# Reordering loads and GpSimd work at the two ends of an attention stage, with two MLP blocks inside its last pair

### Which function is being tuned?

```python
scores = scale * np.matmul(q, k.transpose(0, 1, 3, 2))
cum = np.cumsum(np.log(np.clip(f, 0.0001, 1.0)), axis=-1)
scores = np.where(causal, -1e9, scores + cum[:, :, :, None] - cum[:, :, None, :])
attn = np.exp(scores - scores.max(-1, keepdims=True))
attn = attn / (attn.sum(-1, keepdims=True) + 1e-09)
x = (attn @ v)                      # heads side by side: 2304 x 512
h = x @ w_in; x = np.maximum(0.01 * h, h) @ w_out
h = x @ w2_in; e = np.exp(h - h.max(-1, keepdims=True))
solu = h * e / (e.sum(-1, keepdims=True) + 1e-09)
out = layer_norm(solu) * g_ln @ w2_out
```

### What does the change do?

- SyncE loads the second pair's first queries and keys ahead of the first pair's values; in every pair the decay row is loaded first. The first two blocks of w_in and w_out are issued ahead of the store of the last pair but one's reciprocals.
- GpSimd splits the second pair's first queries and keys ahead of the first values. In the later pairs it splits queries and keys ahead of the MLP input work. In the last pair it does the last piece of MLP input and the first w_in block ahead of the last head's values.
- TensorE computes hidden blocks 0 and 1 in steps 7 and 9 of the last pair, block 2 between the last two weighings; in chunk 1 the hidden blocks run two ahead of the projections.
- VectorE splits the first w_out block in the last step of the last pair, where the reciprocal was; the reciprocal comes after that step. The first block's `slope` and `leaky` go ahead of the last head's read-outs.
- Banks and some buffers move so that these can overlap.

```diff
@@ SyncE, before the first pair
-            load_v(0, 0, True)
             sp.wait_ge(gate_dma, 32)
             load_decay(0, 1, True)
+            load_qk(1, 0, False)
+            load_v(0, 0, True)
             load_v(0, 1, True)
-            load_qk(1, 0, False)
@@ SyncE, pair(hp)
                 for hh in range(2):
+                    load_decay(hp + 1, hh, False)
                     if not (known and 2 * hp + hh + 3 >= HEADS):
                         load_qk(hp + 1 + hh, 1 - hh, False)
                     if hh == 0 and not (known and hp == 0):
                         put_rinv(hp - 1)
                     load_v(hp + 1, hh, False)
-                    load_decay(hp + 1, hh, False)
@@ SyncE, after the last pair
-            put_rinv(PAIRS - 2)
...
-            for n in range(WIN_AHEAD):
+            for n in range(2):
                 load_win(n)
-                if n < 2:
-                    load_wout(n)
+                load_wout(n)
+            put_rinv(PAIRS - 2)
+            for n in range(2, WIN_AHEAD):
+                load_win(n)
             put_rinv(PAIRS - 1)
@@ GpSimd, pair(hp)
                 for hh in range(2):
+                    if known and hp == PAIRS - 1 and hh == 1:
+                        split_first(KD - 1)
+                        split_win(0)
+                    if known and hp == 0 and hh == 0:
+                        split_qk(1, 0, False)
                     split_v(hp, hh, known and hp == 0)
+                    if not (known and (hp == PAIRS - 1 or (hp == 0 and hh == 0))):
+                        split_qk(hp + 1, hh, False)
                     if known and hh == 1 and NORM_PAIR <= hp < NORM_PAIR + KD:
                         normalise_first(hp - NORM_PAIR)
-                    if known and hh == 1 and SPLIT_PAIR <= hp < SPLIT_PAIR + KD:
+                    if known and hh == 1 and SPLIT_PAIR <= hp < PAIRS - 1:
                         split_first(hp - SPLIT_PAIR)
-                    if not (known and hp == PAIRS - 1):
-                        split_qk(hp + 1, hh, False)
@@ ScalarE, after the last pair
+            slope(0, 0, True)
             copy_low(PAIRS - 1, 1, 0)
             copy_low(PAIRS - 1, 1, 1)
@@ VectorE, pair(hp, first, last)
-                    if k == STEPS - 1:
+                    if k == STEPS - 1 and not last:
                         reciprocal(hp)
+                    if k == STEPS - 1 and last:
+                        split_wout(0)
@@ VectorE, after the last pair
+            reciprocal(PAIRS - 1)
             combine(PAIRS - 1, 0, 1)
             combine(PAIRS - 1, 1, 0)
+            leaky(0, 0, True)
             combine(PAIRS - 1, 1, 1)
@@ TensorE, pair(hp, first, last)
-                    if last and k == STEPS - 1:
-                        hidden(0, 0, 0, True)
+                    if last and k in (STEPS - 3, STEPS - 1):
+                        hidden(0, 0, (k - STEPS + 3) // 2, True)
@@ TensorE, after the last pair
             for j in range(EARLY_KEYS):
                 weigh(PAIRS - 1, 1, 0, j)
-            hidden(0, 0, 1, True)
+            hidden(0, 0, 2, True)
             for j in range(QB):
                 weigh(PAIRS - 1, 1, 1, j)
@@ TensorE, first MLP
-            hidden(0, 0, 2, True)
             for n in range(NF):
                 if n + 3 < NF:
                     hidden(0, 0, n + 3, True)
                 if n < NF - 1:
                     project(0, n, True)
             pe.wait_ge(wout_lo, NF)
-            for cn in range(1, CHUNKS):
+            hidden(1, 1, 0, False)
+            project(0, NF - 1, False)
+            hidden(1, 1, 1, False)
+            for n in range(NF):
+                if n + 2 < NF:
+                    hidden(1, 1, n + 2, False)
+                if n < NF - 1:
+                    project(1, n, False)
+            for cn in range(2, CHUNKS):
                 chunk(cn, cn % 2, False)
```

More of the change, by code:

```diff
@@ L110, in mlp_attention_kernel @@
         woutl = place("woutl", [P, NF, DM], F32R)
-        gh = [place(f"gh{p}", [P, CH], F32R) for p in range(2)]
-        gl = [place(f"gl{p}", [P, CH], F32R) for p in range(2)]
+        gh = [None, None]
+        gl = [None, None]
+        for p in (1, 0):
+            gh[p] = place(f"gh{p}", [P, CH], F32R)
+            gl[p] = place(f"gl{p}", [P, CH], F32R)
         slope_h = place("slope_h", [P, CH], F32)
@@ L128, in mlp_attention_kernel @@
         pt_late = NF - -(-QB * S // 512)
+        o_low = place("o_low", [D, S], F32, a)
         pth = [place("pth0", [P, QB, S], F32R, a), place("pth1", [P, QB, S], F32R, [win_at[0] + 2048 * pt_late])]
         ptl = [place("ptl0", [P, QB, S], F32R, a), place("ptl1", [P, QB, S], F32R, [winl_at[0] + 2048 * pt_late])]
-        o_low = place("o_low", [D, S], F32, a)
         negmax = place("negmax", [P, 16], F32, a)
@@ L157, in mlp_attention_kernel @@
         c = [late]
+        st = [place(f"st{p}", [P, 32], F32, c) for p in range(STATS)]
         g_row = place("g_row", [P, FF2], F32, c)
@@ L168, in mlp_attention_kernel @@
         o_t = [place(f"o_t{p}", [P, DM], F32, c) for p in range(2)]
-        st = [place(f"st{p}", [P, 32], F32, c) for p in range(STATS)]
         assert c[0] <= top[0]
@@ L302, in mlp_attention_kernel @@
         SPLIT_PAIR = NORM_PAIR + KD
-        assert SPLIT_PAIR + KD <= PAIRS
+        assert SPLIT_PAIR + KD == PAIRS
         PV_COLS = ((0, 2 * P), (2 * P, S))
@@ L333, in hidden_bank @@
         def hidden_bank(n):
-            return (n + 2) % 4
+            return n % 4
         def tile_banks(t):
-            return ((2, 3), (0, 1), (4, 5))[t % LEAD]
+            return ((0, 1), (2, 3), (4, 5))[t % LEAD]
         def tile_bank_pair(t):
@@ L580, in split_first, with split_piece, split_win @@
                                         ).then_inc(xs_lo, 1)
+            def split_piece(raw, hi, lo, hi_sem, lo_sem, n):
+                nc.gpsimd.tensor_scalar(hi, raw, 1.0, 1.0, ALU.mult, ALU.mult).then_inc(hi_sem, 1)
+                pool.wait_ge(hi_sem, n + 1)
+                nc.gpsimd.tensor_tensor(lo, raw, f32(hi), ALU.subtract).then_inc(lo_sem, 1)
+            def split_win(n):
+                if n == pt_late:
+                    pool.wait_ge(pv_done, 2 * HEADS)
+                pool.wait_ge(win_dma[n % 2], 16 * (n // 2) + 16)
+                split_piece(win_raw[n % 2][:], winh[:, n, :, :].rearrange("p k f -> p (k f)"),
+                            winl[:, n, :, :].rearrange("p k f -> p (k f)"), win_hi, win_lo, n)
             def pair(hp):
@@ L603, in _ @@
                 pair(hp)
[L605 to L615, removed]
+            for n in range(1, NF):
+                split_win(n)
             for cn in range(1, CHUNKS):
@@ L722, in _ @@
             pair(PAIRS - 1, False, True)
-            copy_low(PAIRS - 1, 1, 0)
-            copy_low(PAIRS - 1, 1, 1)
             def slope(cn, n, first):
@@ L731, in slope @@
                 nc.scalar.activation(slope_h[:], bank[:, hidden_bank(n), 0:CH], ACT.Copy, scale=SLOPE).then_inc(h_slope, 1)
+            slope(0, 0, True)
+            copy_low(PAIRS - 1, 1, 0)
+            copy_low(PAIRS - 1, 1, 1)
             def tile_hi(t, p):
@@ L746, in chunk @@
                 for n in range(NF):
-                    slope(cn, n, first)
+                    if not (first and n == 0):
+                        slope(cn, n, first)
                     if n == 0 and not first:
@@ L920, in reciprocal, with split_wout @@
                 nc.vector.transpose(rinv_t[:], rinv[:]).then_inc(rinv_turned, 1)
+            def split_wout(n):
+                dve.wait_ge(wout_dma[n % 2], 16 * (n // 2) + 16)
+                nc.vector.tensor_copy(wouth[:, n, :], wout_raw[n % 2][:]).then_inc(wout_hi, 1)
+                dve.wait_ge(wout_hi, n + 1)
+                nc.vector.tensor_tensor(woutl[:, n, :], wout_raw[n % 2][:], f32(wouth[:, n, :]), ALU.subtract
+                                        ).then_inc(wout_lo, 1)
             def pair(hp, first, last):
@@ L973, in leaky @@
                 nc.vector.tensor_tensor(gl[n % 2][:], g32[:], f32(gh[n % 2][:]), ALU.subtract).then_inc(g_lo, 1)
+            leaky(0, 0, True)
+            combine(PAIRS - 1, 1, 1)
             def store_dve(cn):
@@ L982, in chunk @@
                 for n in range(NF):
-                    if first:
+                    if first and n > 0:
                         split_wout(n)
-                    leaky(cn, n, first)
+                    if not (first and n == 0):
+                        leaky(cn, n, first)
                     if n == 0 and not first:
@@ L1140, in hidden @@
                     pe.wait_ge(h_act, s - 3)
-                elif n == 0:
-                    pe.wait_ge(sc_read, STEPS * PAIRS)
+                elif n < 3:
+                    pe.wait_ge(sc_read, STEPS * PAIRS - 2 + n)
                 o = bank[:, hidden_bank(n), 0:CH]
```

### What does the profiler show before the change?

One profiled execution on the slowest core, in us unless ns is written; L12 is line 12 of the kernel. 1 busy time (PEld: TensorE's weight loads), 2 busy tenths in 40 slices (PEclk: granted clock), 3 DMA queues, 4 the chain that ended last, 5 costly groups with the idle time before them and its releaser, 6 DMA issues.

```text
span 827.3 us, 14809 instructions
## 1 busy us (share of the span) xinstructions
PE 804.9 (97%) x4652; PEld 738.6 (89%) x4652; DVE 541.0 (65%) x1224; ACT 374.9 (45%) x853; POOL 288.1 (35%) x304
## 2 busy tenths in 40 slices
PE   5999999999999999999999999999999999999998
PEld 4888888888899999999999999999998888888886
DVE  6699899998779943443443444344446888888872
ACT  6799999999711211111111111111115566666643
POOL 5778888999755310010010002000445211111100
PEclk9899999999999999999999999999999999999999
DMA  7656667665354300010010020000131334333341
GB/s 174 149 145 167 169 172 180 156 155 151 99 150 145 99 16 1 1 39 1 1 39 1 1 48 17 0 1 1 44 135 39 115 122 135 134 128 131 128 140 51
DMA packets 63852, 74.06 MB, mean 90 GB/s; under 512 B 25856, under 2 KB 46976, under 8 KB 63808
## 3 DMA queue, kind: packets, MB, share of 16 engines
q1 hardware_dynamic: 63808, 73.48, 32.2%
HBM read 59.61 MB, written 13.84 MB: 89 GB/s over the span
## 4 chain that ended last, share of the span: by engine, by line
PE 86%; POOL 4%; issue 4%; DVE 3%; ACT 2%; DMA 1%; DVEq 0%; SPq 0%; ACTq 0%; POOLq 0%
PE bank L1146 23%; PE bank L1211 15%; PE bank L1252 11%; PE bank L1274 8%; PE bank L1215 8%; PE bank L1128 6%; PE bank L1104 5%; PE bank L1277 4%; PE bank L1091 3%; PE bank L1087 3%; DMA wout_raw<-in_w_out 1%; PE bank L1090 1%; DVE ptl L882 1%; POOL k_ll L540 1%; POOL q_hl L543 1%
## 5 line engine op out<-in xcount | busy, mean ns | idle before, releaser
L731 ACT ACTIVATE slope_h<-bank 128x384 f32<-128x384 f32 x96 | 47.2, 492 | 318.2 <-PE bank L1146 277.0
L967 DVE TENSOR_TENSOR g<-bank,slope_h 128x384 f32<-128x384 f32 x96 | 53.4, 556 | 187.7 <-ACT slope_h L731 187.7
L1211 PE MATMUL bank<-gh,wouth 128*128 128x384 f32 x384 | 128.6, 335 | 1.2 <-DVE gh L971 0.8
L1146 PE MATMUL bank<-xh,winh 128*128 128x384 f32 x384 | 128.5, 335 | 0.2 <-POOL winl L608 0.2
L1211 PE MATMUL bank<-gh,woutl 128*128 128x384 f32 x384 | 128.3, 334 | 0.0
L1146 PE MATMUL bank<-xl,winh 128*128 128x384 f32 x384 | 128.3, 334 | 0.0
L1146 PE MATMUL bank<-xh,winl 128*128 128x384 f32 x384 | 128.3, 334 | 0.0
L673 ACT ACTIVATE sc<-sc,negmax 128x128 f32<-128x128 f32 (+4 forms) x160 | 95.7, 598 | 7.8 <-DVE negmax L876 7.4
L564 POOL TENSOR_TENSOR xT<-xT,xl 128x384 f32<-128x384 f32 x20 | 21.5, 1107 | 207.1 <-DMA xl<-rinv_scratch 207.1
L876 DVE CUSTOM_DVE_ANT_0 sc<-bank,dec 128x128 f32<-128x128 f32 (+4 forms) x160 | 86.1, 538 | 10.2 <-PE bank L1091 5.9
L882 DVE TENSOR_TENSOR ptl<-bank,pth 128x128 fp32r<-128x128 f32 (+4 forms) x160 | 77.8, 486 | 13.8 <-ACT pth L682 8.3
(11 more groups left out here) (111 smaller groups left out, 1704.0 us busy)
## 6 DMA issues: line engine op xcount, KB each, us to landing
qk_raw<-in_qkT SPq DMA_DIRECT2D x64, 288.0 KB, 4.2
dec<-cum_scratch SPq DMA_DIRECT2D x31, 288.0 KB, 3.6
y_scratch<-yq SPq DMA_DIRECT2D x17, 512.0 KB, 2.6
yT<-y_scratch SPq DMA_DIRECT2D x68, 128.0 KB, 2.6
win_raw<-in_w_in SPq DMA_DIRECT2D x24, 256.0 KB, 3.0
wout_raw<-in_w_out SPq DMA_DIRECT2D x18, 256.0 KB, 2.7
out_x<-o_t SPq DMA_DIRECT2D x18, 256.0 KB, 2.9
v_raw<-in_v SPq DMA_DIRECT2D x32, 128.0 KB, 2.9
```

The source lines that it names most:

```text
L1146: last = mm(o, w[:, n, k, :], x[:, k, :], start=(m == 0), stop=(m == len(passes) - 1))
L1211: mm(bank[:, 4 + k, 0:CH], w[:, n, P * k:P * k + P], gh[n % 2][:], start=(n == 0 and w is wouth), stop=False)
```

### What were the times without the change?

| | |
|---|---|
| median of three runs | 829.66 us |
| the profiled execution's own time | 829.14 us |
| its span in the profile | 827.3 us |
| TensorE matmul busy | 804.9 us (97%) |
| VectorE, ScalarE, GpSimd busy | 541.0, 374.9, 288.1 us (65%, 45%, 35%) |
| TensorE idle ahead of the score matmuls (L1087), all released by GpSimd's `q_hl` (L543) | 2.3 us |
| chain that ended last: TensorE, GpSimd, issue, VectorE, ScalarE, DMA | 86%, 4%, 4%, 3%, 2%, 1% |

### What was expected?

The prediction took TensorE to bound the kernel almost everywhere, with only idle time and low-clock stretches to win back. Its gains of 0.5 + 0.5 + 0.3 + 0.3 = 1.6 us gave 828.1 us, range 824.9 to 830.0.

### What happened to the run time?

Run time stayed within half a per cent, up by 0.19%.

The changed kernel is slightly slower: 830.49 us median of 20 runs (827.99 to 831.55) against 828.19 us for the kernel before, run beside it. The ratio is 1.0019 with a 95% interval of 1.001 to 1.0028; 0.19% of 828 us is 1.6 us. The profiled execution took 831.13 us for a span of 829.3 us.

A forecast was written before the change was run, and what follows sets the result against it.

The forecast's parts named there:

- slower way: MLP start: third output block 2 us later, TensorE waits it out, first pair gains nothing: 830.5 us; chance of slower 0.13.
- Last pair and MLP start: From 216 to 240 us: filled idle time wins near 1.8 us, waiting for the third output block leaves 0.3 us net.
- First pair: Opening: query and key load issued about 1 us earlier, scores perhaps 0.8 us earlier, TensorE's gap split: 0.5 us gain.
- The clock in the first pair: Between 20 and 26 us: low clock loses 2.6 us; staying up, less likely than not, would give near 825.5 us.
- Later pairs: Pairs after the first: GpSimd's query split ahead of MLP input work wins at most 0.8 us, counted as 0.5 us.
- The extra hidden block before the first chunk's read-out: MLP, ahead of the first chunk's read-out: one more hidden block gives another 0.3 us.

### Why was the prediction wrong?

The prediction was 828.1 us, a gain of 1.6 us from four terms; by the ratio the time rose by 1.6 us, to 830.49 us. The main cause is the late last reciprocal. With it put back in the last step, and nothing else touched, the changed kernel took 827.3 us, 2.2 us less than with it late; with the reciprocal late and the row loads (stored reciprocals, read back for the MLP's second chunk of tokens) issued ahead of it, 826.72 us, 2.8 us less; with the reciprocal made late in the kernel before, 1.5 us more. The second cause is the first pair's new order: with that put back the changed kernel took 1.4 us less, and, with the reciprocal back as well, 2.4 us less. Without both, the rest of the change is worth 3.0 us by the ratio, 2.1 us by the medians.

The sum also started too high: 829.66 us was the median of three executions, and over 20 the kernel before took 828.19 us. That the forecast named 830.5 us for its slower way is therefore luck as a number: it was meant as 0.8 us above 829.66 us.

- **Last pair and MLP start, counted as 0.3 us of gain: 1.8 us won by filling idle time, 1.5 us given back to late loads.** The mechanism was the one named: the reciprocal stands behind one more hidden block, its transpose goes later (3.49 us, forecast some 4), the row loads follow later (1.51 us, forecast about 1). The 1.8 us were right too: with the reciprocal put back, the profiled execution is 0.25 us behind the kernel before at the transpose of the 15th of the 16 pairs and 1.7 us ahead at the end, 1.95 us won. The step that failed is the size of what is given back, that the third output block (the third 128 rows of w_out) "lands no earlier" and TensorE gives back just what it has won. The block was used 1.66 us later, and the changed kernel lost 1.8 us behind the 15th pair instead of winning, so that some 3.8 us were given back in these executions; by the ratios the late reciprocal cost 2.2 us.

  In the kernel before, the block was issued at 232.92 us, as soon as VectorE's split of the first block (231.87 + 1.02 us) had freed its buffer. In the changed kernel that buffer was free at 225.17 us, but SyncE held two w_in blocks, four row loads and then this block behind its wait for the transpose; it went at 233.50 us and needed 8.35 instead of 7.27 us to its use. The first projection, 2.60 us early, had become a third projection (the third hidden block times its block of w_out) 1.17 us late.

  The stretch behind that 2.52 us wait, in part at the lower clock (granted clock 0.91 from 240 to 260 us), took more: ScalarE starts the read-out of chunk 0, the first 384 tokens, at 297.63 instead of 295.55 us. The slower way named in the forecast, a third block 2 us later that TensorE waits out, was the right one and had deserved most of the chance.

```profile
232.92 0.36 SPq L447 DMA_DIRECT2D wout_raw<-in_w_out  x1
...
295.55 0.87 ACT L742 ACTIVATE xT<-bank 128x384 f32 x2 [1.68 <-PE bank L1215]
```

```profile
224.48 0.69 DVE L942 TENSOR_TENSOR woutl<-wout_raw,wouth 128x512 fp32r<-128x512 f32 x1
...
297.63 0.88 ACT L757 ACTIVATE xT<-bank 128x384 f32 x2 [1.68 <-PE bank L1236]
```

- **First pair, counted as 0.5 us of gain.** The step that failed is that a load issued 1 us earlier lands 1 us earlier. The second pair's first queries and keys were issued at 9.42 instead of 10.51 us, and GpSimd's split of them, which waits for this load, began at 16.46 instead of 16.18 us. Both value loads now follow right behind (10.57 to 12.91 us), where before one stood ahead and the other came at 14.68 us; the share of the DMA engines from 14 to 20 us went from 0.86 to 0.96. That this is the reason is argued, not tested. The value split, forecast at about the old time, came after it, and the first weighing 1.3 us later. TensorE's gap of 1.49 us became two, of 1.63 and 1.15 us.
- **The clock in the first pair.** "Less likely than not that the clock stays up" was right in its direction. Not one of 50 executions of kernels with the new order had a mean clock of 0.999 or more, against 24 of 88 with the old one. The prediction took the 0.53 of one trace for the kernel's fixed state, when part of the executions of the kernel before run without it.
- **Later pairs, counted as 0.5 us.** Nothing came of it: from the second to the 15th pair's transpose the kernel before took 168.13 us and the changed one 168.31 us; the six other profiled kernels, with either order, lie between 168.07 and 168.47 us. The step that failed is that a query split placed ahead of the MLP input work is waited for less: from 44 to 212 us TensorE's waits for it rose from 0.5 to 1.9 us, while those for VectorE's low halves of the probabilities (`ptl`) fell from 2.6 to 0.5 us.
- **The extra hidden block before the first chunk's read-out, counted as 0.3 us.** The wait of 0.33 us behind the read-out of chunk 0 is gone, but chunk 2 runs in the old order, and behind the read-out of chunk 1 a wait of 0.22 us appears that the kernel before does not have (0.66 us with the reciprocal put back). The wait was moved by a chunk rather than removed.

```profile
297.82 0.41 PE L1211 MATMUL bank<-gh,wouth 128*128 128x384 f32 x1 [0.33 <-DVE xT L979]
```

```profile
366.36 0.41 PE L1232 MATMUL bank<-gh,wouth 128*128 128x384 f32 x1 [0.22 <-DVE xT L999]
```

Neither of the last two was tried by itself.

That the transfers stand nearly still from 224.4 to 231 us while SyncE waits for the transpose and then stores its rows is what the trace shows: 0 to 31 GB/s, where 335 GB/s follow. The Trainium skill's "DMA: Bandwidth & Descriptors", section "Anatomy of one DMA — SWDGE (gpsimd) path", says that a wait for a semaphore is made by the issuing sequencer ahead of the dispatch, and that the DMA engines only work off what has been handed to them. The section is about transfers issued by GpSimd; for SyncE's the trace agrees, with 6.6 us of next to no traffic.

### What carries over to other kernels?

Before work is pulled forward on the engine that is busiest, look at what next has to come from memory there, and at what the issuing engine waits for ahead of it: a small producer moved back by one step (a reciprocal of 0.21 us, 3.49 us later) can hold up every load behind its store. Loads whose data has long been ready should stand ahead of such a wait; four row loads moved ahead gave 2.8 us. And when executions of one kernel differ by as much as the change is worth, two traces that agree at one point do not show that a change ahead of it was free.

### What did the runs show of the hardware?

The granted clock of the opening differs between executions of one kernel. Of 35 executions of the kernel before, ten have a mean clock of 0.999 or more, two of 0.995 or less, and they take from 826.42 to 830.89 us. In the profile of before, the clock was at its lower level in most of the stretch from 20 to 26 us, behind a gap of 1.49 us; in the changed kernel with the first pair's order put back, the profiled execution passed a gap of 1.63 us at the same place with the clock at 1.00 throughout; in the kernel before with the last reciprocal made late, it fell in the stretch from 32 to 41 us (0.81). The Trainium skill's "TensorE: Matmul & The Clock Gate", Part 1, says that the number of slow matmuls at the start of one kernel varies from run to run. The spread here is of the same kind, but it lies behind gaps from 20 us on and not at the start.

In the same way a wait of 2.52 us ahead of the third projection was followed by a stretch at 0.91 in the changed kernel, and one of 2.94 us, with the first pair's order put back, by 1.00 in the same stretch.
